# Attention outputs formed transposed in column halves, and experts with split products on 256 tokens

### Which function is being tuned?

```python
def _moe_ref(x, w_skip, w_gate, w1, w2):        # N, D, E, F = 3072, 384, 8, 1024
    do_compute = x @ w_skip > 0
    xc = x[do_compute]
    e_idx = np.argmax(xc @ w_gate, axis=1)       # gate_w: its softmax probability
    for e in range(E):
        mask = e_idx == e
        h = np.maximum(xc[mask] @ w1[e], 0.0)
        y[mask] = gate_w[mask, None] * (h @ w2[e])
    out[do_compute] = xc + y

def reference(**kwargs):
    attn_out = _attn_ref(q, k, v, a_re, a_im)    # B, H, S, D = 4, 8, 768, 48
    x = attn_out.transpose(0, 2, 1, 3).reshape(B * S, H * D)
    x = _moe_ref(x=x, **moe)
    h = x @ w_in                                 # 384 -> 2048
    sp = np.where(h > 20.0, h, np.log1p(np.exp(np.minimum(h, 20.0))))
    return (h * np.tanh(sp)) @ w_out
```

### Which lines change?

In attention the output of a head is formed transposed: the values and the state, padded to 64 columns a head, become the stationary operand, the masked scores and the queries stream (128 columns), and even heads write partitions 0 to 63, odd heads 64 to 127. ScalarE copies the transposed outputs, TensorE turns them back a step later, and ScalarE places them. The values come padded from the host. The loops of steps are unrolled. In the experts tiles have 256 tokens, every product is three of high and low parts, and each expert's weights are staged raw, rounded by ScalarE and subtracted by VectorE in halves. In routing the feed-forward's weights pass through two buffers of half the size.

```diff
-    v_t = [sb(f"v{i}", [P, DM]) for i in range(2)]
+    v_t = [sb(f"v{i}", [P, H, DP]) for i in range(2)]
     decay = [sb(f"decay{i}", [P, 2, DM]) for i in range(2)]
     qrot = [sb(f"qrot{i}", [P, H, 2, D]) for i in range(2)]
     krot = [sb(f"krot{i}", [P, H, 2, D]) for i in range(2)]
     qkT = [sb(f"qkT{i}", [2 * D, 2, H, P]) for i in range(2)]
     att = sb("att", [P, H, P])
-    state = [sb(f"state{i}", [2 * D, H, D]) for i in range(2)]
+    state = [sb(f"state{i}", [2 * D, H, DP]) for i in range(2)]
+    yT = [sb(f"yT{i}", [P, H // 2, P]) for i in range(2)]
...
+    def turn_unit(n, u):
+        return 5 * n + u
+
+    def back_unit(n):
+        return 5 * (n + 2) + 4
+
+    def wait_evacuated(eng, unit):
+        n, u = divmod(unit, 5)
+        if u < 4 and n < NT:
+            eng.wait_ge(qk_ok, 4 * n + u + 1)
+        elif u == 4 and n >= 2:
+            eng.wait_ge(x_ok, n - 1)
+        else:
+            wait_evacuated(eng, unit - 3)
...
+            def place(n):
+                act.wait_ge(y_back, n + 1)
+                act.activation(x_sb[:, n, 0:DM].rearrange("p (h d) -> p h d", h=H),
+                               psT[back_unit(n) % 3].rearrange("p (h d) -> p h d", h=H)[:, :, 0:D], ACT.Copy)\
+                   .then_inc(x_ok, 1)
...
+                if n:
+                    place(n - 1)
                 act.wait_ge(y_sum, n + 2)
-                act.activation(flat(x_sb[:, bass.ds(n, 1), 0:DM]), psY[:, 0:DM], ACT.Copy).then_inc(y_ok, 1)
-            with act.Fori(0, B - 1) as i:
-                for c in range(NC):
-                    step(i, c, False)
-            for c in range(NC):
-                step(B - 1, c, True)
+                act.activation(yT[c % 2][:], psY.rearrange("p (h t) -> p h t", h=H // 2), ACT.Copy).then_inc(yT_ok, 1)
+            for n in range(NT):
+                step(n // NC, n % NC, n // NC == B - 1)
+            place(NT - 1)
...
                     pe.wait_ge(kv_read, i * CK + c + 1)
                     for h in range(H):
                         mm = pe.matmul(psKV[0:2 * D, h * D:(h + 1) * D], krot[c % 2][:, h].rearrange("p r d -> p (r d)"),
-                                       v_t[c % 2][:, h * D:(h + 1) * D], start=True, stop=True)
+                                       v_t[c % 2][:, h, 0:D], start=True, stop=True)
                     mm.then_inc(kv_sum, 1)
                 if not (last and c + 2 >= NC):
                     log_sums(n + 2, False)
                 more = not (last and c + 1 >= NC)
                 if more:
-                    turn(n + 1, (c + 1) % NC, range(3))
+                    turn(n + 1, (c + 1) % NC, range(4))
+                if n:
+                    give_back(n - 1)
                 if c:
                     pe.wait_ge(state_ok, i * CK + c)
-                pe.wait_ge(y_ok, n + 1)
+                if n:
+                    pe.wait_ge(yT_ok, n)
                 for h in range(H):
                     if h % 4 == 0:
                         pe.wait_ge(masked, 2 * n + h // 4 + 1)
-                    mm = pe.matmul(psY[:, h * D:(h + 1) * D], att[:, h], v_t[c % 2][:, h * D:(h + 1) * D],
-                                   start=True, stop=(c == 0))
+                    low = h % 2 * DP
+                    y = psY[low:low + DP, h // 2 * P:(h // 2 + 1) * P]
+                    mm = pe.matmul(y, v_t[c % 2][:, h], att[:, h], start=True, stop=(c == 0))
                     if c:
-                        mm = pe.matmul(psY[:, h * D:(h + 1) * D], qkT[c % 2][:, 0, h], state[c % 2][:, h],
-                                       start=False, stop=True)
-                    if more and h == H // 2 - 1:
-                        turn(n + 1, (c + 1) % NC, (3,))
+                        mm = pe.matmul(y, state[c % 2][:, h], qkT[c % 2][:, 0, h], start=False, stop=True)
                 mm.then_inc(y_sum, 1)
+
+            def give_back(n):
+
+                pe.wait_ge(yT_ok, n + 1)
+                wait_evacuated(pe, back_unit(n) - 3)
+                for pair in range(H // 2):
+                    mm = pe.transpose(psT[back_unit(n) % 3][:, pair * P:(pair + 1) * P], yT[n % 2][:, pair], ident[:])
+                mm.then_inc(y_back, 1)
...
+XT = 2 * P
+MAX_TILES = B * S // XT + E_N
+TL = 2 * (MAX_TILES + 1)
+HALF = KD * F1 // 2
...
-            for n in range(2):
-                sp.dma_start(loads.stage[n], loads.ffn_src[n]).then_inc(loads.ffn_in[n], 16)
-            sp.wait_ge(w_lo, 2 * (TURNS // 3))
-            for n in range(2):
-                load_expert(sp, loads, n, n)
+            for p in range(4):
+                if p >= 2:
+                    sp.wait_ge(w_lo, p - 1)
+                sp.dma_start(loads.stage[p % 2], loads.ffn_src[p // 2][:, p % 2 * PIECE:(p % 2 + 1) * PIECE])\
+                    .then_inc(loads.ffn_in[p % 2], 16)
+            for m in range(2):
+                sp.wait_ge(w_lo, 3 + m)
+                load_expert(sp, loads, 0, m)
...
-    xT = sb("xT", [P, KD, P])
-    hid = sb("hid", [P, KF1, P])
...
+    expert_hi = [sb(f"w_expert_hi{n}", [P, KD * F1], F32R)[:] for n in range(2)]
+    expert_lo = [sb(f"w_expert_lo{n}", [P, KD * F1], F32R)[:] for n in range(2)]
...
+    xT_hi = sb("xT_hi", [P, KD, XT], F32R)
+    xT_lo = sb("xT_lo", [P, KD, XT], F32R)
+    hid_hi = sb("hid_hi", [P, KF1, XT], F32R)
+    hid_lo = sb("hid_lo", [P, KF1, XT], F32R)
...
+            with sp.Fori(0, E_N - 1) as e:
+                sp.wait_ge(w1lo_ok, (e + 1) * WP)
+                sp.sem_inc(ticks["sp"])
+                load_expert(sp, loads, e + 1, 0)
+                sp.wait_ge(w2lo_ok, (e + 1) * WP)
+                sp.sem_inc(ticks["sp"])
+                load_expert(sp, loads, e + 1, 1)
...
+            def x_high(t):
+                act.wait_ge(x_turned, t + 1)
+                act.activation(by_half(xT_hi[:]), psT[:, :, 0:DM].rearrange("p h (k t) -> p h k t", k=KD), ACT.Copy)\
+                   .then_inc(xhi_ok, 1)
+
+            def expert(e, first):
+                act.wait_ge(loads.expert_in[0], e * 16 + 16)
+                for m in range(WP):
+                    act.activation(w1_part(w1_hi, m), w1_part(w1_raw, m), ACT.Copy).then_inc(w1hi_ok, 1)
+                t0, t1 = tiles(act, e), tiles(act, e + 1)
+                act.wait_ge(loads.expert_in[1], e * 16 + 16)
+                if not first:
+                    act.wait_ge(y_sum, t0 + 1)
+                for m in range(WP):
+                    act.activation(w2_part(w2_hi, m), w2_part(w2_raw, m), ACT.Copy).then_inc(w2hi_ok, 1)
+                with act.Fori(t0, t1) as t:
+                    for q in range(NB):
+                        act.wait_ge(h_sum, t * NB + q + 1)
+                        act.activation(hid_hi[:, 2 * q:2 * q + 2], psH[:, q].rearrange("p (f t) -> p f t", f=2), ACT.Relu)\
+                           .then_inc(hhi_ok, 1)
+                    x_high(t + 1)
+            x_high(0)
+            expert(0, True)
+            with act.Fori(1, E_N) as e:
+                expert(e, False)
...
+            def x_low(t):
+                dve.wait_ge(xhi_ok, t + 1)
+                dve.tensor_tensor(by_half(xT_lo[:]), psT[:, :, 0:DM].rearrange("p h (k t) -> p h k t", k=KD),
+                                  by_half(xT_hi[:]).bitcast(F32), ALU.subtract).then_inc(xlo_ok, 1)
 
             def keep(t):
-                dve.wait_ge(xg_in, t * 16 + 16)
+                dve.wait_ge(xg_in, (t + 1) * TH * 16)
                 dve.tensor_copy(xn[:], xg[:]).then_inc(kept, 1)
-            turn(0)
+
+            def add_up(t):
+
+                dve.wait_ge(y_sum, t + 2)
+                dve.wait_ge(yk_free, t + 2)
+                for h in range(TH):
+                    op = dve.scalar_tensor_tensor(yk[:, h], psY[:, h, 0:DM], gate[:, h:h + 1], xk[:, h], ALU.mult, ALU.add)
+                op.then_inc(y_ok, 1)
+
+            def expert(e):
+                for m in range(WP):
+                    dve.wait_ge(w1hi_ok, e * WP + m + 1)
+                    dve.tensor_tensor(w1_part(w1_lo, m), w1_part(w1_raw, m), w1_part(w1_hi, m).bitcast(F32), ALU.subtract)\
+                       .then_inc(w1lo_ok, 1)
+                for m in range(WP):
+                    dve.wait_ge(w2hi_ok, e * WP + m + 1)
+                    dve.tensor_tensor(w2_part(w2_lo, m), w2_part(w2_raw, m), w2_part(w2_hi, m).bitcast(F32), ALU.subtract)\
+                       .then_inc(w2lo_ok, 1)
+                t0, t1 = tiles(dve, e), tiles(dve, e + 1)
+                with dve.Fori(t0, t1) as t:
+                    add_up(t - 1)
+                    dve.wait_ge(kept, t + 1)
+                    dve.wait_ge(y_ok, t + 1)
+                    dve.tensor_copy(gate[:], tile_gates[:, bass.ds(t * TH, TH)])
+                    dve.tensor_copy(xk[:], xn[:]).then_inc(moved, 1)
+                    for q in range(NB):
+                        dve.wait_ge(hhi_ok, t * NB + q + 1)
+                        dve.scalar_tensor_tensor(hid_lo[:, 2 * q:2 * q + 2], psH[:, q].rearrange("p (f t) -> p f t", f=2), 0.0,
```

(166 more changed lines are left out.)

115 lines of the change are left out of this document (42 added, 73 removed).

### What does the profiler show before the change?

How to read it: one execution, slowest core, us unless ns; L and a number is a source line. 1 busy time by engine, 2 the same in 40 slices (tenths; PEclk the granted TensorE clock), 3 DMA queues, 4 the chain that set the end, 5 groups by cost and what they waited for, 6 DMA issues and landing times. The chain is left out here.

```text
span 1021.3 us, 14959 instructions
## 1 busy us (share of the span) xinstructions
PE 895.8 (88%) x5358; PEld 763.8 (75%) x5359; DVE 530.3 (52%) x810; ACT 456.3 (45%) x708; POOL 208.4 (20%) x194
## 2 busy tenths in 40 slices
PE   0069699999999653899999949999999999999998
PEld 0015499999999323778778738999999999999998
DVE  6967555656564375111111116666565565655654
ACT  6696733444442440001101117565565565655654
POOL 8760234444442242122122200000000000000000
PEclk9979789999999786899999959999999999999999
DMA  9000112323230714145544130001010020000000
GB/s 382 34 0 0 32 48 71 116 69 116 69 117 17 294 47 201 30 162 200 219 175 168 31 108 1 1 32 31 1 62 1 1 62 1 19 13 1 31 1 31
DMA packets 22784, 76.50 MB, mean 75 GB/s; under 512 B 2418, under 2 KB 14708, under 8 KB 19412
## 3 DMA queue, kind: packets, MB, share of 16 engines
q1 hardware_dynamic: 20564, 69.23, 18.8%
q0 software_dynamic: 2176, 6.69, 2.1%
HBM read 63.32 MB, written 12.59 MB: 74 GB/s over the span
## 5 line engine op out<-in xcount | busy, mean ns | idle before, releaser
L1364 PE MATMUL ps_ffn<-w_ffn_hi,g_hi 128*128 128x384 f32 x384 | 131.3, 342 | 0.0
L1366 PE MATMUL ps_ffn<-w_ffn_hi,g_lo 128*128 128x384 f32 x384 | 129.5, 337 | 0.0
L1365 PE MATMUL ps_ffn<-w_ffn_lo,g_hi 128*128 128x384 f32 x384 | 128.9, 336 | 0.0
L1366 PE MATMUL ps_ffn<-x_hi,w_ffn_lo 128*128 128x512 f32 x288 | 114.7, 398 | 0.0
L1365 PE MATMUL ps_ffn<-x_lo,w_ffn_hi 128*128 128x512 f32 x288 | 114.6, 398 | 0.0
L1364 PE MATMUL ps_ffn<-x_hi,w_ffn_hi 128*128 128x512 f32 x288 | 113.2, 393 | 1.2 <-DVE x_lo L1316 1.2
L1335 DVE SCALAR_TENSOR_TENSOR tb<-tb,ps_ffn 128x512 f32<-128x512 f32 x96 | 65.9, 687 | 73.8 <-ACT tb L1287 73.8
L1125 ACT ACTIVATE hid<-ps_moe 128x512 f32<-128x512 f32 x32 | 19.1, 597 | 185.1 <-PE ps_moe L1175 185.1
L1273 ACT ACTIVATE tb<-ps_ffn 128x512 f32<-128x512 f32 x96 | 57.3, 597 | 96.1 <-PE ps_ffn L1366 96.1
L1175 PEld LDWEIGHTS ps_moe<-xT,w_expert 128*128 128x128 f32 x768 | 90.3, 196 | 6.5 <-issue 2.5
L1175 PE MATMUL ps_moe<-xT,w_expert 128*128 128x128 f32 x768 | 90.6, 279 | 2.1 <-issue 2.1
(11 more groups left out here) (187 smaller groups left out, 1644.5 us busy)
## 6 DMA issues: line engine op xcount, KB each, us to landing
w_expert<-w_in SPq DMA_DIRECT2D x16, 1536.0 KB, 9.7
qk<-qk_in SPq DMA_DIRECT2D x24, 384.0 KB, 3.3
cos<-a_re_in SPq DMA_DIRECT2D x4, 1152.0 KB, 12.0
sin<-a_im_in SPq DMA_DIRECT2D x4, 1152.0 KB, 14.3
v<-v_in SPq DMA_DIRECT2D x24, 192.0 KB, 3.2
x_all<-x_sb SPq DMA_DIRECT2D x4, 1152.0 KB, 5.5
xg<-x_all SPq DMA_DIRECT2D x6, 768.0 KB, 5.6
out<-ob SPq DMA_DIRECT2D x24, 192.0 KB, 1.9
```

The costliest lines, as they stand in the source:

```text
L1364: pe.matmul(out_ap, l_hi, r_hi, start=start, stop=False)
L1365: pe.matmul(out_ap, l_hi, r_lo, start=False, stop=False)
L1366: return pe.matmul(out_ap, l_lo, r_hi, start=False, stop=stop)
```

### What were the times without the change?

| what | value |
|---|---|
| median of 3 runs | 1019.49 us (1017.18 to 1020.22) |
| profiled execution | 1023.02 us, its span 1021.3 us |
| busy in the span | PE 88%, DVE 52%, ACT 45%, POOL 20% |
| 127 to 335 us (attention loop) | PE 205.3 of 208.0 us, DVE 120.1, ACT 78.3, POOL 78.7; clock 0.98 |
| 335 to 413 us (routing) | PE 41.0 of 78.0 us, DVE 40.6, ACT 22.5; clock 0.76 |
| 413 to 588 us (experts) | PE 175.0 of 175.0 us, DVE 28.8, ACT 19.1, POOL 37.8; clock 0.99 |
| 588 to 1021 us (feed-forward) | PE 415.1 of 433.0 us, DVE 248.4, ACT 244.3; clock 0.98 |
| weights of two experts | loaded from 378.6 us on; further ones from 437.3 to 546.3 us |
| attention, four transposes of one unit | 0.44 us from start to start |
| ScalarE's copy of 96x512 out of PSUM | 0.60 us |

### What did the forecast say?

TensorE was taken to bound both the experts and the attention loop. From 1019.5 us, 33 saved in the experts, 11 given back (start, scatter, routing) and 3 saved in attention gave 995 us, range 975 to 1014.

### Faster or slower?

Run time went down by 3.0%.

The changed kernel takes 989.63 us (median of 4 runs, 987.52 to 991.75) against 1019.86 us for the kernel before beside it (4 runs): a ratio of 0.9695, 95% interval 0.9641 to 0.9748. The profiled execution took 991.46 us, its span is 989.7 us, 31.6 us shorter than before.

The account below looks back on a forecast made before the run.

Parts of the forecast that it names:

- A rounded product of 256 columns: Experts: one such product should take about 0.12 us, judged from feed-forward products of 384 and 512 columns.
- the saving at 33 us: Experts: eight tiles at 17.7 us, against 21.9 us for two old tiles, save 33 us.
- the floor for the attention: Attention's old output products: 0.112 us per record seems the price of loading 128 weight columns.
- Eight tiles of 256 for sixteen of 128: Experts: sixteen old tiles over eight experts most likely mean two in each, so eight tiles of 256 tokens.
- 6 us lost before the first product: Start of the experts: 6 us come back because the first expert's weights must be split before the first product.
- the later splits hidden: Experts: splitting the later weights fits beside the 8.4 us second product.
- 3 us in routing: Routing: 3 us come back because four pieces of weights share two buffers.
- 2 us for a longer scatter: End of the experts: the longer last scatter adds 2 us.
- Attention 3 us shorter in 24 steps: Attention loop: 0.9 us less a step, against 0.45 for transposes and 0.1 to 0.3 waiting; about 3 us less.
- the overlap of the column halves: Attention's output products: in the order written, about one record in four can overlap; 0.9 us less per step.
- The path to a slower kernel, 1030 us: Halves don't overlap and ScalarE delays transposes (+15), uneven experts need nine tiles (+18): 1030 us; slower had chance 0.07.
- The terms that were too dark: Attention put at only about 3 us less; routing at 3 us and the last scatter at 2 us more.

### Why was the prediction right, and where its terms were off?

The forecast was 995 us in a range of 975 to 1014, faster with chance 0.88. The kernel takes 989.6 us against 1019.9, 3% less (ratio 0.9695, interval 0.9641 to 0.9748). The reasoning held for the experts; for the attention only the sign did.

**The main cause** is the form of the experts' products together with the tile of 256 tokens. The experts take 143.3 us of TensorE, without a gap, where they took 175.5. That is 32.2 us less, of which 6.0 us go back before their first product; the profiled span is 31.6 us shorter in all. Two runs show that both halves are needed. With one plain float32 product in place of the three rounded ones, all else as changed, the kernel took 1021.8 us, as much as before. With the three rounded products on tiles of 128 tokens it took 1080.1 us, 6% more than before; the records alone would take about 202 us at full clock, more than the old 175.5, and waits and half the clock come on top. The attention gives a further 7 to 9 us: that much slower was the changed kernel with the old attention put back.

- *A rounded product of 256 columns was put at 0.12 us, a tile at 17.7 us, the saving at 33 us.* Right: 0.12 us is what the trace shows, a tile takes 143.3 / 8 = 17.9 us and the saving is 32.2 us. The pace followed from the feed-forward's records of 384 and 512 columns (0.175 and 0.23 us) by a straight line. That line does not go on downwards: with 128 columns a rounded record took 0.112 us, as plain float32 records of 48 columns did before. All these have 128 weight columns; with 96 weight columns and 48 streamed ones a record took 0.083 us, so it is the weight columns that set this floor. A tile of 256 lies just above it, and so the change pays. The forecast had named the floor for the attention but not tried it on the experts; at 256 columns that did no harm.
- *Eight tiles of 256 for sixteen of 128.* Right, by the count of records; it was read from the count of tiles and the even spacing of the weight loads, which made it likely and did not prove it.
- *6 us lost before the first product, the later splits hidden.* Right in size: 15.8 us against 9.8, with a wait of 6.2 us for the first expert's low part. The forecast took the splitting itself for the reason. The trace shows that the first of these weights had landed 30 us before their rounding began, and that ScalarE sat idle until the first tokens were there, since the rounding stands behind their copy in its program; about 4 of the 6 us (an estimate from the trace, not tested) hang on this order. Later splits cost nothing, since the second product of a tile of 256 lasts 8.3 us; with tiles of 128 each of them showed as a wait of 1.8 us.
- *3 us in routing and 2 us for a longer scatter.* Too much: routing is 0.7 us longer, the end of the experts and the feed-forward together 0.6 us shorter.
- *Attention 3 us shorter in 24 steps.* The sign was right, the size was off by two to three times: with the old attention put back the kernel took 998.7 us, 9.0 us more by the medians and 6.9 by the profiled spans. The step that failed was the overlap of the column halves, put at one record in four because the program writes two records of values and two of the state per head in turn. The two halves overlap almost wholly: 32 records take 1.96 us instead of 3.45, and 3.66 us when all heads are forced into one half (kernel 1028.0 us). So 1.5 us a step were gained here, not 0.9. Against it stand 0.56 us for the four transposes back (0.45 was foreseen) and about 0.43 us around the last turn before them (0.1 to 0.3 was foreseen); of these, 0.29 us end with a copy of ScalarE. The net is 9.08 to 8.63 us a step, 0.45 us, or 10.4 us in the loop, and 1.8 us go back at its end, where the last outputs are still to be copied, turned and placed.
- *The path to a slower kernel, 1030 us, by halves that don't overlap and nine tiles.* Neither came. The first of them alone would have undone the gain: the run with all heads in one half took 1028.0 us, 38 us more than the changed kernel.
- The terms that were too dark (attention by some 5 us, routing and scatter by 5 us) outweigh a start of the attention that is 3.1 us later in the profiled execution. Most of that is chance: the start is 2.3 us late with the old attention too, at a granted clock of 0.57 in the stretch before it, and only 0.8 us late in the run with tiles of 128 tokens, which has the changed attention, with a clock of 0.69 there. What decides between the two clocks stays open.

### What carries over to other kernels?

Price a product of split parts by records, not by columns. Three rounded records beat two plain float32 ones at 256 streamed columns (0.36 against 0.43 us), and lose at 128 (0.34 against 0.22), where the pace is that of 128 weight columns. So the tile and the form of the product are one decision. Where the outputs are narrow, here 48 columns padded to 64, try writing neighbouring ones to different column halves so that TensorE runs both; count in the turn back and the copies. And when an engine waits for prepared weights, look whether the engine that prepares them was idle before: its order of work may cost more than the work.

### What did the runs show of the hardware that was not expected?

- Two chains of plain float32 matmuls in different column halves, each of four records (values, then state), run side by side although the program has all four of one head before those of the next. Records start in the order four of values, four of state, at 0.055 to 0.061 us apart on average; in one half the same instructions come in pairs, 0.11 us apart. The Trainium skill, "TensorE: Matmul & The Clock Gate", section "Part 3: Packing small matmuls — row/col tiling", says that matmuls start and end strictly in program order. Its promise that column groups run at the same time is borne out here; its order of starts is not, by these groups of four.
- Behind the output block comes a small delay of TensorE that the trace puts down to no wait: from the start of the last output record to that of the next step's first score 0.20 us pass, where records of one half come 0.11 us apart. The Trainium skill, "TensorEngine Tiling (Array Packing)", section "Tiling Modes", says that a change of the tiling mode drains TensorE; the trace fits that, and no run isolates it.
- The experts begin at half the clock (0.50) for 5.3 us, in which 25 records pass at 0.21 us each in place of 0.12. That costs 2.3 us, but not because of the change: the clock was already at 0.50 from 402.7 us on, 11.5 us in which TensorE's records cover only 2.35 us, and the kernel before shows the same for 4.7 us.
- With tiles of 128 tokens TensorE worked without a gap for 18.7 us, from the stage's first product on, at a clock of 0.50 all the while, and waits of 1.8 us were followed by 14 to 17 us at half the clock three times in seven.
